# Attention and two MLP layers: two sets of score banks for the first four tiles, first loads by 256 queries, one late weight part fewer on VectorE

### What is the reference?

```python
q_pool = q.reshape(B, H, S // 2, 2, D).mean(axis=3)          # B 2, H 8, S 1152, D 64
scores = matmul(q_pool, k.transpose(0, 1, 3, 2)) / sqrt(D)
attn = exp(scores - max(scores)); attn = attn / (sum(attn) + 1e-9)
x = matmul(attn, v)                                          # as 1152 tokens x 512
h = x @ moe_w_in;  x = maximum(0.01 * h, h) @ moe_w_out      # 512 x 2048, 2048 x 512
h = x @ moe2_w_in; y = (h * tanh(softplus(h))) @ moe2_w_out
```

### What does the change do?

Tiles 0 to 3 write their scores to banks 0 to 3 and 4 to 7 in turn, so tiles 2 to 4 wait for the reduction two tiles back; tile 0's transposes come after tile 4's scores, and on VectorE its copy after tile 4's reduction. The first pair's q is loaded and split by head and in groups of 256 queries (the second group with the 64 tail queries), GpSimd and VectorE sharing the groups; VectorE takes the last one between later tiles. Two of the first loads are issued by ScalarE. GpSimd takes the split of pair 1 two steps later, and the load of pair 1's q waits for the first head's low parts and its tail. Tiles 1 to 3 have three warming matmuls ahead of their signal, later steps without values two instead of four. The 36 warming transposes at the start stay. In the second layer GpSimd makes 12 low weight parts and VectorE four, at other steps.

```diff
-    HELD = 11
+    HELD = 12
+    HELD_AT = (5, 7, 10, 12)
...
+        def bank_set(tile):
+            return 4 * (tile % 2) if tile < LATE else 0
+        def score_banks(tile):
+            return ps[:, bank_set(tile):bank_set(tile) + 4, 0:PIECE]
...
+        TAIL_Q = slice(NQ - D, NQ)
+        GROUP_Q = [slice(0, 2 * P), slice(2 * P, 4 * P)]
+        LOAD_Q = [slice(0, 2 * P), slice(2 * P, NQ)]
...
     # SyncE
-            sp.dma_start(k_raw[0][:, 0, :], k[0, 0]).then_inc(k_in[0], 16)
-            sp.dma_start(q_raw[0:D, :, :], q[0, 0:D]).then_inc(q_twice[0], 16)
-            sp.dma_start(q_raw[D:P, :, :], q[0, 0:D]).then_inc(q_twice[1], 16)
+            load_first_q(0, 0, 0)
             sp.dma_start(k_raw[0][:, 1, :], k[0, 1]).then_inc(k_in[1], 16)
-            sp.dma_start(qB[0:D], q[0, D:P]).then_inc(q_twice[2], 16)
-            sp.dma_start(qB[D:P], q[0, D:P]).then_inc(q_twice[3], 16)
+            for hh, g in [(1, 0), (0, 1), (1, 1)]:
+                for half in range(2):
+                    load_first_q(hh, g, half)
...
                 if n == 1:
-                    sp.wait_ge(q_first_sum, 2)
+                    for g in range(2):
+                        sp.wait_ge(q1_lo[0, g], 1)
+                    sp.wait_ge(q_first_tail, 1)
...
     # GpSimd
-            first_pair_B()
+            first_pair(1, 0)
+            first_pair(0, 1)
+            first_tail(0)
+            first_tail(1)
...
-                    if t == 0:
+                    turn = t - 2 if n == 0 else t
+                    if turn == 0:
                         sum_q(n + 1)
...
     # ScalarE
+            act.dma_start(k_raw[0][:, 0, :], k[0, 0]).then_inc(k_in[0], 16)
+            act.dma_start(q_raw[D:P, :, LOAD_Q[0]], q[0, 0:D, :, LOAD_Q[0]]).then_inc(q1_in[0, 0, 1], 16)
...
+            first_q_hi(0, 0)
             first_k_hi(0)
-            first_q_hi(0)
-            first_q_hi(1)
+            first_k_hi(1)
             for step in range(STEPS):
+                if step == 6:
+                    first_q_hi(1, 1)
...
     # VectorE
+            first_q_sum(0, 0)
+            first_q_lo(0, 0)
             first_k_lo(0)
-            first_q_sum(0)
-            first_q_sum(1)
-            first_q_lo(0)
-            first_q_lo(1)
-            dve.tensor_copy(q_tail[:, 0, 0, :], q_sum[:, TAILS[0]]).then_inc(q_first_tail, 1)
+            first_k_lo(1)
             for step in range(STEPS):
-                if 0 <= step - LATE < TILES:
+                if 0 <= step - LATE < TILES and step != LATE:
                     copy_of_first(step - LATE)
...
+                if step == 6:
+                    first_q_lo(1, 1)
                 if step < TILES:
                     row_max(step)
-                if step == 0:
-                    first_k_lo(1)
+                if step == LATE:
+                    copy_of_first(0)
+                if step == 5:
+                    first_q_sum(1, 1)
...
-                for late in range(HELD, NF):
-                    if s == NM + LAG + 1 + 2 * (late - HELD):
-                        split_w_lo(NF + late)
+                if s - NM in HELD_AT:
+                    split_w_lo(NF + HELD + HELD_AT.index(s - NM))
...
     # TensorE
-                if tile >= 1:
+                if n == 0 and t in (5, 7):
+                    pe.wait_ge(q1_lo[PLACE[t][1], 1], 1)
+
+                if tile > LATE:
                     pe.wait_ge(max_done, tile)
+                elif tile >= 2:
+                    pe.wait_ge(max_done, tile - 1)
...
+                if 1 <= tile < LATE:
+                    last = keep_warm(3, base, PIECE)
                 last.then_inc(scores_ready, 1)
...
-                if tile:
+                if tile == 0:
+                    pe.wait_ge(max_done, LATE)
+                else:
...
-                if 0 <= step - LATE < TILES:
+                if 0 <= step - LATE < TILES and step != LATE:
                     transpose(step - LATE)
                 if step < TILES:
                     scores(step)
+                if step == LATE:
+                    transpose(0)
...
-                elif step < TILES:
-                    keep_warm()
+                elif LATE <= step < TILES:
+                    keep_warm(2, 7, 0)
```

More of the change, by code:

```diff
@@ L108, in attention_two_mlps @@
         k_in, q_in, v_in = [sem("k_in0"), sem("k_in1")], sem("q_in"), [sem(f"v_in{j}") for j in range(4)]
-        q_twice = [sem(f"q_twice{j}") for j in range(4)]
         q_moved = [sem(f"q_moved{j}") for j in range(4)]
@@ L112, in attention_two_mlps @@
         k_first_hi, k_first_lo = sem("k_first_hi"), sem("k_first_lo")
-        q_first_sum, q_first_hi, q_first_lo = sem("q_first_sum"), sem("q_first_hi"), sem("q_first_lo")
-        qB_sum, qB_hi, qB_lo = sem("qB_sum"), sem("qB_hi"), sem("qB_lo")
+        HG = [(hh, g) for hh in range(2) for g in range(2)]
+        q1_in = {(hh, g, half): sem(f"q1_in{hh}{g}{half}") for hh, g in HG for half in range(2)}
+        q1_sum = {at: sem("q1_sum%d%d" % at) for at in HG}
+        q1_hi = {at: sem("q1_hi%d%d" % at) for at in HG}
+        q1_lo = {at: sem("q1_lo%d%d" % at) for at in HG}
         k_split, q_split = sem("k_split"), sem("q_split")
@@ L130, in attention_two_mlps @@
         y_act, y_dve, stored = sem("y_act"), sem("y_dve"), sem("stored")
-        def score_banks():
-            return ps[:, 0:4, 0:PIECE]
+        def bank_set(tile):
+            return 4 * (tile % 2) if tile < LATE else 0
+        def score_banks(tile):
+            return ps[:, bank_set(tile):bank_set(tile) + 4, 0:PIECE]
         PLACE = {0: (0, 0, 0), 1: (0, 0, P), 2: (0, 1, 0), 3: (0, 1, P),
@@ L192, in group_ended, with first_raw, first_in, first_st @@
             return made[0] if made and made[2] == KT else None
-        TAILS = [slice(NQ - D, NQ), slice(0, D)]
-        FIRST = [slice(0, P), slice(P, NQ)]
+        TAIL_Q = slice(NQ - D, NQ)
+        GROUP_Q = [slice(0, 2 * P), slice(2 * P, 4 * P)]
+        LOAD_Q = [slice(0, 2 * P), slice(2 * P, NQ)]
+        def first_raw(hh):
+            return (q_raw, q_first)[hh]
+        def first_in(engine, hh, g):
+            for half in range(2):
+                engine.wait_ge(q1_in[hh, g, half], 16)
+        def first_st(part, hh, g):
+            c = hh * NQ + g * 2 * P
+            return q_st[:, 0, part, c:c + 2 * P]
         def w_slot(part, ft, a, b):
@@ L218, in _, with load_first_q @@
         def _(sp):
-            qB = q_first[:, :, :]
-            sp.dma_start(k_raw[0][:, 0, :], k[0, 0]).then_inc(k_in[0], 16)
-            sp.dma_start(q_raw[0:D, :, :], q[0, 0:D]).then_inc(q_twice[0], 16)
-            sp.dma_start(q_raw[D:P, :, :], q[0, 0:D]).then_inc(q_twice[1], 16)
+            def load_first_q(hh, g, half):
+                c = LOAD_Q[g]
+                sp.dma_start(first_raw(hh)[half * D:half * D + D, :, c], q[0, hh * D:hh * D + D, :, c])\
+                    .then_inc(q1_in[hh, g, half], 16)
+            load_first_q(0, 0, 0)
             sp.dma_start(k_raw[0][:, 1, :], k[0, 1]).then_inc(k_in[1], 16)
-            sp.dma_start(qB[0:D], q[0, D:P]).then_inc(q_twice[2], 16)
-            sp.dma_start(qB[D:P], q[0, D:P]).then_inc(q_twice[3], 16)
+            for hh, g in [(1, 0), (0, 1), (1, 1)]:
+                for half in range(2):
+                    load_first_q(hh, g, half)
             def load_v(head):
@@ L259, in move_q @@
                     for half in range(2):
-                        sp.dma_start(q_tail[half * D:half * D + D, n % 2, hh, :], q_sum[hh * D:hh * D + D, TAILS[hh]])\
+                        sp.dma_start(q_tail[half * D:half * D + D, n % 2, hh, :], q_sum[hh * D:hh * D + D, TAIL_Q])\
                             .then_inc(q_tailed, 16)
@@ L301, in _, with first_pair, first_tail @@
                                base=0, pattern=[[-1, P]], channel_multiplier=1).then_inc(ident_ready, 1)
[L303 to L312, removed]
+            def first_pair(hh, g):
+                raw, c = first_raw(hh), GROUP_Q[g]
+                first_in(pool, hh, g)
+                pool.tensor_tensor(raw[:, 0, c], raw[:, 0, c], raw[:, 1, c], ALU.add).then_inc(q1_sum[hh, g], 1)
+                pool.wait_ge(q1_sum[hh, g], 1)
+                pool.tensor_scalar(first_st(0, hh, g), raw[:, 0, c], 1.0, 1.0, ALU.mult, ALU.mult).then_inc(q1_hi[hh, g], 1)
+                pool.wait_ge(q1_hi[hh, g], 1)
+                pool.tensor_tensor(first_st(1, hh, g), raw[:, 0, c], first_st(0, hh, g).bitcast(F32), ALU.subtract)\
+                    .then_inc(q1_lo[hh, g], 1)
+            def first_tail(hh):
+                raw = first_raw(hh)
+                first_in(pool, hh, 1)
+                pool.tensor_tensor(q_tail[:, 0, hh, :], raw[:, 0, TAIL_Q], raw[:, 1, TAIL_Q], ALU.add)\
                     .then_inc(q_first_tail, 1)
-                pool.wait_ge(qB_hi, 1)
-                pool.tensor_tensor(q_st[:, 0, 1, c], raw[:, 0, :], q_st[:, 0, 0, c].bitcast(F32), ALU.subtract)\
-                    .then_inc(qB_lo, 1)
             def sum_q(n):
```

(69 more changed lines are left out.)

### What did one profiled run look like?

How to read it: one execution, slowest core, us unless ns; L and a number is a source line. 1 busy time by engine, 2 the same in 40 slices (tenths; PEclk the granted TensorE clock), 3 DMA queues, 4 the chain that set the end, 5 groups by cost and what they waited for, 6 DMA issues and landing times.

```text
span 626.2 us, 12911 instructions
## 1 busy us (share of the span) xinstructions
PE 616.8 (98%) x5172; PEld 552.0 (88%) x5172; DVE 449.5 (72%) x884; ACT 313.5 (50%) x594; POOL 230.8 (37%) x193
## 2 busy tenths in 40 slices
PE   7999999999999999999999999999999999999998
PEld 6866666666666789999999999999999999999997
DVE  4788888888888456834333365658999888888886
ACT  3677777777778634212111033346555544445542
POOL 3877877878779479600000026730000000000000
PEclk9999999999999999999999999999999999999999
DMA  8725436336322035400000013330200100001001
GB/s 258 245 60 156 101 101 191 81 116 172 79 66 74 31 101 180 157 2 1 1 1 1 0 33 111 126 102 1 68 1 2 51 1 2 2 0 51 1 1 52
DMA packets 18604, 43.43 MB, mean 69 GB/s; under 512 B 4080, under 2 KB 5616, under 8 KB 18544
## 3 DMA queue, kind: packets, MB, share of 16 engines
q1 hardware_dynamic: 18544, 42.61, 22.5%
HBM read 31.52 MB, written 2.36 MB: 54 GB/s over the span
## 4 chain that ended last, share of the span: by engine, by line
PE 97%; DMA 1%; POOL 1%; issue 0%; SPq 0%; DVE 0%; POOLq 0%
PE ps L820 33%; PE ps L849 32%; PE ps L794 13%; PE ps L760 9%; PE ps L776 8%; PE ps L750 1%; DMA q_first<-in_q_dram 1%; PE ps L715 1%; POOL q_first L309 0%; DVE prob L562 0%; POOL q_st L315 0%; POOL q_st L311 0%; SPq L224 0%; SPq L223 0%; DVE y_out L682 0%
## 5 line engine op out<-in xcount | busy, mean ns | idle before, releaser
L820 PE MATMUL ps<-x_hi,w_st 128*128 128x384 f32 x768 | 213.3, 339 | 0.5 <-issue 0.5
L849 PE MATMUL ps<-g_hi,w_st 128*128 128x384 f32 x768 | 210.0, 335 | 0.0
L820 PEld LDWEIGHTS ps<-x_hi,w_st 128*128 128x128 f32 x768 | 140.5, 188 | 1.5 <-issue 1.3
L849 PEld LDWEIGHTS ps<-g_hi,w_st 128*128 128x128 f32 x768 | 140.1, 188 | 0.1
L820 PE MATMUL ps<-x_lo,w_st 128*128 128x384 f32 x384 | 129.9, 338 | 0.0
L849 PE MATMUL ps<-g_lo,w_st 128*128 128x384 f32 x384 | 128.6, 335 | 0.0
L367 POOL TENSOR_TENSOR w_st<-w_raw,w_st 128x512 fp32r<-128x512 f32 x54 | 75.1, 1416 | 126.2 <-ACT w_st L448 126.2
L361 POOL TENSOR_SCALAR prob<-prob,recip 128x1152 f32<-128x1152 f32 x72 | 88.5, 1230 | 39.8 <-DVE recip L580 39.2
L562 DVE TENSOR_SCALAR_CACHE_REDUCE prob<-ps 128x1152 f32<-128x1152 f32 x72 | 97.7, 1357 | 4.9 <-PE ps L760 2.7
L417 ACT ACTIVATE prob<-prob,negmax 128x1152 f32<-128x1152 f32 x72 | 91.4, 1269 | 5.5 <-DVE prob L562 5.5
L611 DVE TENSOR_TENSOR g_raw<-ps,g_raw 128x384 f32<-128x384 f32 x48 | 26.7, 555 | 91.2 <-ACT g_raw L472 91.2
(11 more groups left out here) (61 smaller groups left out, 602.9 us busy)
## 6 DMA issues: line engine op xcount, KB each, us to landing
w_raw<-in_w_dram SPq DMA_DIRECT2D x32, 512.0 KB, 3.4
q_st<-q_raw SPq DMA_DIRECT2D x28, 288.0 KB, 4.8
v_all<-in_v_dram SPq DMA_DIRECT2D x16, 288.0 KB, 3.4
q_raw<-in_q_dram SPq DMA_DIRECT2D x7, 576.0 KB, 3.9
k_even<-in_k_dram SPq DMA_DIRECT2D x8, 288.0 KB, 4.2
k_odd<-in_k_dram SPq DMA_DIRECT2D x8, 288.0 KB, 5.1
out_dram<-y_out SPq DMA_DIRECT2D x12, 192.0 KB, 2.0
q_raw<-in_q_dram SPq DMA_DIRECT2D x2, 288.0 KB, 4.4
```

Of the source, the lines that this page charges most:

```text
L820: last = pe.matmul(up_bank(u), w_slot(a, ft, kt * P, kt * P + P), (x_hi, x_lo)[b][:, kt, tokens(bk)], start=(kt == 0 and n == 0), stop=(kt ...
L849: last = pe.matmul(down_bank(dt), w_slot(a, ft, DM + dt * P, DM + dt * P + P), (g_hi, g_lo)[b][:, u % NG, :], start=(ft == 0 and n == 0), ...
```

### What were the times without the change?

| | |
|---|---|
| median of 3 runs | 628.98 us (627.89 to 630.23) |
| the profiled execution's own time | 628.02 us |
| its span | 626.2 us |
| TensorE matmul busy | 616.8 us (98%) |
| VectorE busy | 449.5 us (72%) |
| ScalarE busy | 313.5 us (50%) |
| GpSimd busy | 230.8 us (37%) |
| granted TensorE clock, as a share of full | 1.00 |
| TensorE's longest wait, for GpSimd's first low part of q | 1.8 us, once |

### What did the forecast say?

The prediction took the kernel as bound by TensorE, busy for 98% of the span from its first matmul on. 628.98 - 4.0 + 0.7, and 0.2 for a small loss, gave 625.9 us, range 624.3 to 628.2.

### Did it help?

Change in run time: -0.44%.

The changed kernel takes 625.62 us, the median of 17 runs (624.91 to 629.31); the kernel before took 628.77 us beside it (17 runs, 627.46 to 630.44). The ratio is 0.9956, with a 95% interval of 0.9947 to 0.9965: 2.8 us less, with 2.2 to 3.3 us inside the interval. The profiled executions have spans of 623.5 us against 626.2 us, 2.7 us less. One execution of the last experiment took 2062.2 us and is left out of its ratio.

The account below looks back on a forecast made before the run.

Parts of the forecast that it names:

- Where TensorE is not full: At the front, where scores of tiles 0 to 3 wait for VectorE's reductions, 1.36 us, and tile 2 for GpSimd, 1.77 us.
- Tile 5 starts 4.0 us earlier: Front: with two sets of banks, tile 5's scores start near 18.7 instead of 22.67 us, 4.0 us earlier.
- The pacing of the reductions: Tiles 1 to 4: VectorE and ScalarE pace the reductions at about 1.7 us each instead of 2.6 to 3.9.
- VectorE's extra sum and low part cost 0.7 us: Steps 5 and 6: the second head's sum and low part, about 0.4 us each, give back about 0.7 us.
- 3.3 us left at tile 9, less 0.2 for later loads: From tile 9 values fill TensorE; the 3.3 us left should last to the end, with 0.2 for a small loss.
- the way to the other side: Pair 1's q load goes out some 4 us later; if moved q lands after 33.3, the gain is gone: 629.5 us.
- The second layer's weight parts bring nothing, as TensorE does not wait there: Second layer: the moved weight parts bring no gain, as TensorE does not wait there.

Follow-up runs that it names:

- the last experiment: The changed kernel with the first three weight loads issued only behind pair 2's loads, near 54 us: 624.97 us, ratio 0.9944 to the kernel before.

### Why was the prediction right?

The forecast was 625.9 us (624.3 to 628.2), the measured time is 625.62 us. That the total came out so near is partly luck. Of the forecast lead of 4.0 us at tile 5, 3.2 was there; the 0.7 us to be given back came out at 0.2; the loss of 0.2 for later loads came out at 1.05; and the 0.7 us of the second layer, put at nothing, made up for most of what was missing. That is 2.7 us in the two traces against 3.1 forecast.

**The main cause.** Most of the gain is at the front: two sets of score banks together with an earlier split of the first q let TensorE start tile 9 at 31.31 instead of 33.27 us, 1.96 us earlier, and the MLP layers 1.94 us earlier. Neither half does it alone. With two sets of banks alone the kernel took 629.32 us, ratio 1.0019, slower than before. With the new loads and split, one set of banks and the new weight parts it took 627.07 us, ratio 0.9977, and the weight parts alone account for 0.9989 of that, which leaves about 0.7 us for the loads and the split. The whole change has 0.9956, and 0.9967 without the weight parts (an estimate from the two ratios), about 2.1 us. The other part is 0.70 us in the second MLP layer, where TensorE had waited for VectorE's last low weight part.

**Where TensorE is not full.** I said the front has idle time and that what lead is left at tile 9 would last to the end. It held: the lead at tile 9, 1.96 us, was 1.94 at the start of the MLP layers and 1.95 at 471 us.

**Tile 5 starts 4.0 us earlier.** It started at 19.44 instead of 22.67, 3.23 us earlier. The pacing of the reductions was as I forecast, 1.7 us each: they start at 9.48, 11.13, 12.99, 14.84 and 16.38, 1.54 to 1.86 us apart. (The 2.6 to 3.9 us that I set against this are the steps between the scores; the reductions of the kernel before start 2.53 to 3.37 us apart.) But the reduction of tile 4 starts at 16.38, not at 15.8. Some 0.35 us of that is the start: I had tile 0 unmoved, and it began at 8.37 instead of 8.03, because the 36 warming transposes took 6.92 us in this execution and not 6.39. (In the other three profiled kernels with the new loads it began at 8.65 to 9.26, behind VectorE's low part of k; in the four with the old loads at 7.56 to 8.47.) The other mis-sized part is GpSimd's. Its sum of pair 1's q waited 2.09 us for the load and ended at 17.59, and the normalisation of tile 1 stood behind it. TensorE's transposes of tile 1 began at 18.86, 1.09 us after its last work and 0.53 us after VectorE's copy of tile 0, the other thing they need, had ended.

**VectorE's extra sum and low part cost 0.7 us.** From tile 6 to tile 7 the step took 3.12 us (21.99 to 25.11) instead of 2.65, which is 0.47 us; the steps beside it, with two warming matmuls instead of four, took 2.55 and 2.51, where I had expected 2.65 with either number. From tile 5 to tile 8 the lead thus fell by only 0.22 us.

**3.3 us left at tile 9, less 0.2 for later loads.** This is the step that failed: 1.96 us was left. The lead was still 3.01 us at tile 8. Then TensorE waited 1.28 us for the moved q of pair 1. Its split on GpSimd goes out later than before, since the load of that q now waits for the first head's parts (issued at 12.41 instead of 7.70), and the last move was issued at 24.7 and landed 5.6 to 6.4 us later. I had named this chain as the way to the other side, with the whole gain gone; it took a third of the lead, 1.05 us. The profile blames GpSimd's low part of k for this wait, because that instruction ended last. With the first weight loads put behind the move, tile 9 followed tile 8 after 2.61 us while that same instruction ended later still, at 31.82; and with these loads issued near 54 us the profile named the moved q, for 1.04 us. In that kernel no weights stood beside the move, and its slowest part still took 6.6 us, so they aren't the whole reason for its length. The Trainium skill, "DMA: Bandwidth & Descriptors", section "Issuing engines are not separate DMA queues", states that DMAs started by the scalar, sync or gpsimd engine run on the same 16 DMA engines and interleave with each other. Here all of them are SyncE's, and the trace agrees as far as the median landing of the moves fell from 6.2 to 4.6 us without the weights. The moves also fill these engines alone: without the weights they were busy for 95 to 99% from 24 to 28 us, at 196 to 277 GB/s. Why the four moves get no more than that, and why the slowest took 6.6 us here and 5.4 us with the weights behind it, stays open.

**The second layer's weight parts bring nothing, as TensorE does not wait there.** Wrong. In the kernel before, VectorE's low weight part for the last slice ended at 475.97 and TensorE's unit began at 476.07, 4.90 us after the one before it instead of 4.20. With this part of the change alone, the kernel took 627.90 us, ratio 0.9989 (0.9979 to 0.9998), and the units were 4.20 us apart. That edit also moves ScalarE's last high parts; which of the moved parts matters most is not shown. I had read the slices of the page, which show TensorE at nine tenths and more everywhere in that layer; a pause of 0.53 us doesn't show in slices of 16 us. The list of waits had it, as "issue".

**Not in the forecast: the clock at tile 2.** With two sets of banks alone TensorE is done with tiles 0 and 1 early and stands idle for 3.12 us until GpSimd's low part arrives; its granted clock was then 0.50 of full between 15.6 and 17.2 us, 1.2 GHz, and tile 9 started 0.92 us later than before. With ten more matmuls in that gap the clock stayed at 1.00, the way from tile 2 to tile 5 took 8.00 us instead of 9.48, and the ratio went from 1.0019 to 0.9988. The mean clock was 0.997 or less in all twelve runs without the ten matmuls, and 1.000 in eleven of twelve with them. The change avoids this because the first 256 queries of the second head, which tile 2 needs, are split earlier; tile 2 then starts at 11.02 and the gap isn't there. The Trainium skill, "TensorE: Matmul & The Clock Gate", section "What's actually happening", has an idle state at 1.2 GHz and a busy one at 2.4 GHz; the trace agrees with 0.50 and 1.00 in these windows. The kernel before had a smaller gap, 1.77 us, at that place. Of its 34 runs beside four of the experiments, 20 had a mean granted clock of 1.000 and a median of 627.94 us, and 11 had 0.997 or less and a median of 629.07 us. Of the 17 runs of the changed kernel 12 had 1.000, with a median of 625.56 us, and three had 0.997 or less. By the runs at full clock the change is thus worth 2.4 us, and by the medians of these two groups (628.41 and 625.62) 2.8 us, so some 0.4 us may go with the clock. This is an estimate: the two groups weren't run beside each other. That the lower clock in those runs of the kernel before fell at tile 2 is argued from the profile of the kernel with the two sets of banks alone; no such run of the kernel before was profiled.

### What carries over to other kernels?

A second set of buffers only brings what the next wait leaves over: look up when the following operand is ready, and if the engine would stand idle for it, move that operand too or fill the gap. When a lead at the start of a kernel is estimated, follow it to the first point where a transfer made later by the change has to be there; the lead is cut to that transfer's landing. An idle gap that costs nothing by itself can still cost the clock of the work behind it. A pause of half a microsecond on a bound engine is in the list of waits, not in the slices of the page, and one unit's start against the next one's shows its full cost.

### What did the runs show of the hardware?

- An idle gap of 3.12 us on TensorE was followed by a granted clock of 0.81, 0.50 and 0.58 in the next 4.4 us, and a gap of 1.77 us in the profiled run of the kernel before by 1.00. A gap of 3.92 us, in the kernel with the first weight loads behind the move, was followed by a granted clock of 0.50 and twelve score matmuls in 1.80 us instead of 1.05.
- The place of the same loads decided their cost: three weight loads of 512 KB put between a move and the next pair's loads (at 30.8 us) cost 3.6 us against the changed kernel, and the same loads at 53.6 us cost nothing.
- Four moves of 288 KB from SBUF to SBUF, with no load from memory beside them, kept the DMA engines busy for 95 to 99% at 196 to 277 GB/s; loads from memory kept them as busy at 342 to 393 GB/s in the same execution.
- The start varies between executions. In the four profiled ones with the new first loads VectorE's first sum started at 5.51, 6.07, 6.67 and 6.68 us and the first scores at 8.37, 8.65, 9.24 and 9.26. In the first of them the scores followed the 36 warming transposes, and in the others a low part of VectorE that came behind that sum. The same 36 transposes took 5.54 to 6.92 us in the eight profiled executions.
